# SBUF layout: TensorE's operands on multiples of 2048 bytes, the small tiles behind them

### Which function is being tuned?

```python
w = softmax(weight)                      # 8 heads x 7 taps
x = sum_k w[h, k] * x_padded[b, s + k]   # 4 x 4096 x 192, padded in front
x = x.reshape(16384, 192)
h = x @ moe_w_in                         # 192 -> 2048
x = np.maximum(h, 0.0) ** 2 @ moe_w_out  # 2048 -> 192
h = x @ moe2_w_in
return np.maximum(0.01 * h, h) @ moe2_w_out
```

### Which lines change?

A tile `to_line` of 480 float32 in each partition, which nothing reads or writes, goes ahead of all others. `inp`, `act`, the `g` tiles, the tiles of the sums and `conv` move up to directly behind `zeros`, and the small tiles of the taps, `ident`, `diag` and the raw inputs come behind them. No instruction, operand, size or wait is changed.

```diff
+LINE = 512
...
+        sb("to_line", [P, LINE - 32])
         win_hi = [sb(f"win_hi{m}", [P, PAIRS, UNITS, P], F32R) for m in (A, B)]
         win_lo = [sb(f"win_lo{m}", [P, PAIRS, UNITS, P], F32R) for m in (A, B)]
...
         zeros = sb("zeros", [P, TILE], F32R)
+        inp = [sb(f"inp{i}", [P, 2, UNITS, TILE], F32R) for i in range(2)]
+
+        act = sb("act", [P, ACT_RING, TILE])
+        g = sb("g", [P, RING, TILE])
+        g_hi = sb("g_hi", [P, RING, TILE], F32R)
+        g_lo = sb("g_lo", [P, RING, TILE], F32R)
+
+        sum_low = sb("sum_low", [P, TILE])
+        rest_low = sb("rest_low", [P, TILE])
+        rest_both = sb("rest_both", [P, TILE])
+        rest_swapped = sb("rest_swapped", [P, TILE])
+        y = [sb(f"y{m}", [P, TILE]) for m in (A, B)]
+        y_rest = [sb(f"y_rest{m}", [P, TILE]) for m in (A, B)]
+
+        conv = sb("conv", [P, TILE])
+        conv_rest = sb("conv_rest", [P, HALF])
         tap_zero = sb("tap_zero", [P, 1])
         tap_unused = sb("tap_unused", [P, 1])
...
         x_raw = sb("x_raw", [P, width])
         x_raw_rest = sb("x_raw_rest", [P, TAPS - 1 + HALF])
-        conv = sb("conv", [P, TILE])
-        conv_rest = sb("conv_rest", [P, HALF])
...
-        inp = [sb(f"inp{i}", [P, 2, UNITS, TILE], F32R) for i in range(2)]
...
```

### What did one profiled run look like?

The page is one execution under the profiler, slowest core; times in us unless marked ns, Lnnn a source line. Parts: engine busy times, 40 slices in busy tenths (PEclk is TensorE's granted clock), DMA queues, the critical chain, the costliest instruction groups (busy, mean ns, idle before and its releaser), DMA issues.

```text
span 2287.9 us, 52806 instructions
## 1 busy us (share of the span) xinstructions
PE 2278.4 (100%) x19486; PEld 1891.6 (83%) x19486; DVE 1807.4 (79%) x2923; ACT 1454.9 (64%) x2565; POOL 1.7 (0%) x9
## 2 busy tenths in 40 slices
PE   9999999999999999999999999999999999999999
PEld 7888888888888888888888888888888888888887
DVE  8977888778887778877788777887778877788876
ACT  7766666666666666666666666666666666666665
POOL 0000000000000000000000000000000000000000
PEclk9999999999999999999999999999999999999999
DMA  3101101011000110001100011011010010110100
GB/s 121 47 24 32 32 14 28 23 32 32 16 25 23 32 32 16 25 23 32 32 16 25 23 32 32 16 26 32 23 32 22 24 28 23 32 32 14 28 16 24
DMA packets 37157, 65.39 MB, mean 29 GB/s; under 512 B 4496, under 2 KB 8464, under 8 KB 37136
## 3 DMA queue, kind: packets, MB, share of 16 engines
q1 hardware_dynamic: 36848, 64.83, 10.6%
q10 hardware_dynamic: 288, 0.28, 0.0%
HBM read 19.21 MB, written 12.58 MB: 14 GB/s over the span
## 4 chain that ended last, share of the span: by engine, by line
PE 99%; ACT 0%; DMA 0%; DVE 0%; ACTq 0%; issue 0%
PE h_ps L256 45%; PE y_ps L256 30%; PE rest_ps L256 20%; PE h_ps L257 2%; PE y_ps L257 1%; PE rest_ps L257 1%; DMA x_raw_first<-x_first 0%; PE rest_ps L322 0%; ACT act L405 0%; ACT rest_low L453 0%; DVE rest_both L708 0%; DVE y_rest L722 0%; ACTq L56 0%; ACT rest_swapped L464 0%; ACT sum_low L457 0%
## 5 line engine op out<-in xcount | busy, mean ns | idle before, releaser
L256 PE MATMUL h_ps<-inp,win_hi 64*128 64x512 f32 x3072 | 1040.4, 392 | 1.0 <-ACT act L405 1.0
L257 PE MATMUL h_ps<-inp,win_hi 64*128 64x512 f32 x3072 | 1040.4, 392 | 0.0
L413 ACT ACTIVATE g_hi<-g 128x512 fp32r<-128x512 f32 x1024 | 636.0, 632 | 337.2 <-DVE g L694 165.2
L405 ACT ACTIVATE act<-h_ps 128x512 f32<-128x512 f32 x1024 | 554.8, 594 | 404.0 <-PE h_ps L257 396.4
L256 PE MATMUL y_ps<-g_hi,wout 64*128 64x512 f32 x2048 | 802.1, 392 | 0.0
L257 PE MATMUL y_ps<-g_hi,wout 64*128 64x512 f32 x2048 | 802.0, 392 | 0.0
L699 DVE TENSOR_TENSOR g_lo<-g,g_hi 128x512 fp32r<-128x512 f32 x1024 | 688.1, 690 | 133.3 <-ACT g_hi L413 92.0
L256 PEld LDWEIGHTS h_ps<-inp,win_hi 64*128 64x128 f32 x3072 | 564.3, 184 | 121.9 <-issue 1.5
L256 PE MATMUL h_ps<-inp,win_lo 64*128 64x512 f32 x1536 | 601.2, 392 | 0.0
L257 PE MATMUL h_ps<-inp,win_lo 64*128 64x512 f32 x1536 | 601.2, 392 | 0.0
L257 PEld LDWEIGHTS h_ps<-inp,win_hi 64*128 64x128 f32 x3072 | 564.3, 184 | 0.2
(11 more groups left out here) (64 smaller groups left out, 2248.7 us busy)
## 6 DMA issues: line engine op xcount, KB each, us to landing
inp<-inp SPq DMA_DIRECT2D x126, 256.0 KB, 3.8
x_raw<-x_tiles SPq DMA_DIRECT2D x32, 259.0 KB, 3.2
out_tiles<-y SPq DMA_DIRECT2D x32, 256.0 KB, 2.0
out_tiles<-y_rest SPq DMA_DIRECT2D x32, 128.0 KB, 2.3
x_raw_rest<-x_rest SPq DMA_DIRECT2D x31, 131.0 KB, 3.0
stage_in<-w_in_a SPq DMA_DIRECT2D x4, 384.0 KB, 4.0
stage_out<-w_out_a SPq DMA_DIRECT2D x4, 384.0 KB, 4.2
stage_in<-w_in_b SPq DMA_DIRECT2D x4, 384.0 KB, 4.1
```

The lines of the kernel that those rows point to most:

```text
L256: nc.tensor.matmul(banks[0][:, :], left[0], right[0], start=start, stop=stop)
L257: return nc.tensor.matmul(banks[1][:, :], left[1], right[1], start=start, stop=stop)
L405: nc.scalar.activation(act[:, c % ACT_RING, :], h_ps[c % RING][:, :], ACT.Relu if m == A else ACT.Copy).then_inc(h_emptied, 1)
L413: nc.scalar.activation(g_hi[:, c % RING, :], g[:, c % RING, :], ACT.Copy).then_inc(g_hi_ready, 1)
```

### How long did it take before?

| | |
|---|---|
| median of 3 runs | 2292.45 us (2289.66 to 2292.8) |
| the profiled execution | 2290.16 us, span 2287.9 us |
| PE busy | 2278.4 us, 100% of the span, 19486 matmuls |
| PEld (weight loads) busy | 1891.6 us, 83%, 19486 loads, 184 ns each |
| DVE busy | 1807.4 us, 79% |
| ACT busy | 1454.9 us, 64% |
| DMA, mean | 29 GB/s |

### Did it help?

The kernel now needs 2.8% less time.

The kernel after the change took 2226.51 us (median of 4 runs, 2225.56 to 2228.02), against 2292.62 us for the one before beside it: a ratio of 0.9715, with a 95% interval of 0.9698 to 0.9732.

A forecast was written before the change was run, and what follows sets the result against it. The prediction took TensorE's matmul pace alone to bound the kernel and the surplus per pair to be fixed, so 2292 plus 0. It predicted 2291 us, 8 times in 10 between 2265 and 2300.

The forecast's parts named there:

- TensorE's pace alone sets the time: Whole kernel: matmuls are 99% of the chain that ended last, so the change acts only through the pitch of pairs.
- one nanosecond a pair is worth some 10 us: All matmul pairs: one nanosecond a pair would give 2282 us, against 2292 with no gain.
- Some 20 ns of each pair are not streaming: Steady pairs of `down` and `up`: 234 and 233 ns against 213 needed at 2.4 GHz, about 195 us in all.
- they are a fixed cost, not one of the address: Each matmul pair: the 20 ns look like a limit outside the array, fixed for each pair; likeliest sum 2292 plus 0.
- the surplus does not show at the lower clock: Pairs of zeros at the lower clock: four take 1.70 us, 425 ns each, just the streaming, so the 20 ns are hidden.
- The products of zeros lie at another place than the streams: `zeros` lies at another distance from a multiple of 2048 than `inp` and `g`, yet its pairs come every 230 ns.
- Only one slice of the weights in four crosses a multiple of 2048: Weight slices lie 512 bytes apart, so one in four crosses, yet the pitch is even; counted against an address cost.
- If crossing a line were the whole 20 ns: Streamed rows of 2048 bytes, each crossing one multiple of 2048: without that cost the time would be about 2100 us.
- The strongest way to slower: Tiles at one phase make weight loads, streams and other engines' writes collide: 2 ns more a pair, 2312 us; slower 0.12.

### Why was the prediction wrong?

The main cause of the gain, shown by the runs: while TensorE streams one row of 2048 bytes it loads the weights of the next pair, and the pitch of the pairs (the time from the start of one to the start of the next) depends on the distance in SBUF between those weights and that stream. Before, the streams stood 32 bytes further past a multiple of 512 than the weights, and a pair took 233.3 ns; the new layout puts both at the same place, and a pair takes 226.6 ns. With 9739 pairs, one after the other, these 6.7 ns are the 65 us.

Point by point:

- *TensorE's pace alone sets the time, and one nanosecond a pair is worth some 10 us.* Right. 6.7 ns became a span shorter by 64.2 us, and the share of the chain is 99% as before.
- *Some 20 ns of each pair are not streaming, and they are a fixed cost, not one of the address.* This is the step that failed. A third of it hangs on the layout: 233.3 has become 226.6 ns, of which some 213 are streaming (an estimate: half of the 427 ns that a pair takes at half the clock). The other 13 ns stayed in each of the eight layouts measured. The reason given was that the surplus does not show at the lower clock, where pairs of zeros come every 427 ns in both kernels; that does not tell a cost of addresses from a fixed one. (That this is the lower clock is itself read from the pitch: the trace has no record of the granted clock before 4.3 us.)
- *The products of zeros lie at another place than the streams, and their pitch is the same; so the place does not matter.* The rows could not carry this. Those products read weights and stream from one tile, at the good distance in both kernels, and the few of them that were read still take about 230 ns each, most likely because the pace had not settled: behind a stall the kernel after the change also needs nine pairs at 231 ns before it runs at 227. In the kernel with all tiles 32 bytes on, steps of 227 ns set in at the fourth of these products, by the trace's start times, and go on in `up`; so the zeros can run at the fast pitch as well.
- *Only one slice of the weights in four crosses a multiple of 2048, and the pitch is even; so crossing costs nothing.* True, but it was the wrong question. With nothing moved to a multiple of 2048 and only the new order of the tiles, every streamed row crosses one, and the kernel takes 2225.66 us; with the streams on multiples of 2048 and the weights left 128 bytes past one, it takes 2282.18 us. With every tile 32 bytes past such a multiple it is as fast as after the change, 2227.65 us. The alignment that gave the change its shape is not what pays.
- *If crossing a line were the whole 20 ns, the time would be 2100 us; one nanosecond a pair would give 2282.* The gain of 6.7 ns lies between the two, and outside the range that was stated. No row of before could give this size, as its steady stretch shows a single distance.
- *The strongest way to slower is that all tiles begin at the same phase and collide, for 2312 us.* The sign was the other way round. It is the same phase that is fast, and 32 bytes between weights and streams that are slow: with the streams alone moved by 32 bytes the time is 2292.57 us.

That it is the weights against the stream, and not against the tiles that ScalarE and VectorE write, rests on three findings. With `act`, `g` and the tiles of the sums left as after the change, and only the streams `inp`, `g_hi` and `g_lo` moved by 32 bytes, the gain was gone, at 2292.57 us. With only `wout`, the weights of `down`, moved by 32 bytes, pairs that read `win` alone, the weights of `up`, keep 227 ns and pairs that read `wout` take 233 ns in the same phase, for 2264.09 us in all. And the pitch is the same whether those engines work or not. At the end of both kernels there is a stretch in which they are idle (columns: PE, PEld, DVE, ACT and GpSimd, then the granted clock and the DMA share), with two pairs of the timeline behind it, nine steps apart. Before:

```profile
2279.40:2281.85 2.45, 2.45 (x24) 2.05 (x22) 0.00 (x0) 0.00 (x0) 0.00 (x0) 1.00 0.00 0
2279.59 0.39 PE L256 MATMUL y_ps<-g_lo,wout 64*128 64x512 f32 x1
...
2281.69 0.39 PE L256 MATMUL y_ps<-g_hi,wout 64*128 64x512 f32 x1
```

After:

```profile
2215.25:2217.60 2.35, 2.35 (x24) 1.96 (x22) 0.00 (x0) 0.00 (x0) 0.00 (x0) 1.00 0.00 0
2215.39 0.39 PE L255 MATMUL y_ps<-g_lo,wout 64*128 64x512 f32 x1
...
2217.43 0.39 PE L255 MATMUL y_ps<-g_hi,wout 64*128 64x512 f32 x1
```

The nine steps take 2.10 us before and 2.04 us after, 233 and 227 ns each, as everywhere else, with no DMA at work either. So no write of another engine and no transfer is needed for the slow pace.

A rival was that TensorE falls into one of several paces by the timing of its start and keeps it. The trace after the change speaks against it: the pairs lose their pace at 46 us, where one load of weights starts 0.15 us late and ten steps take 234 ns on average, and find 227 ns again by themselves; and each kernel comes back to its own pitch behind its last stall of about 1 us, which lies between 52 and 56 us.

The page "SBUF — State Buffer" of the Trainium skill says, in the section "SBUF: two separate sides", that PE never waits on anyone there. As far as the other engines go, the trace agrees: the pitch of 233 ns before and 227 ns after is the same with them idle. The page "TensorE: Matmul & The Clock Gate" of the Trainium skill gives PE, in the section "Step-by-step: what each phase is for", two independent read ports, one for the stream and one for the weights. The runs do not bear out full independence of these two: between the kernels at 226.6 and at 233.3 ns no instruction differs, only where the tiles lie.

What in the memory makes the two reads meet is not shown by any run. Nor is the set of good distances: multiples of 512 are good, 32 bytes past one gave 233.3 ns, 32 bytes short of one (for `wout` alone) 233, 128 bytes short 232.3 ns, and others were not tried.

### What carries over to other kernels?

Where matmuls run back to back and each loads its own weights, it can pay to put the tiles that are loaded and the tiles that are streamed at the same place past a multiple of 512 bytes, as here, with float32 weights in slices of 512 bytes and streams of 2048 (other sizes were not tried); small tiles allocated between them are enough to shift one against the other by 32 bytes and cost 3% here. An absolute alignment is not needed and, for one of the two alone, brought nothing or nearly nothing. When the pitch of the busiest engine exceeds what its columns need, read the addresses of both operands beside the trace before calling the surplus fixed, and take the pitch from the steady part, not from the first pairs after a stall.

### What did the runs show of the hardware?

- The pitch of a pair of 64-row matmuls over 512 columns at the clock's upper level took three steady means by layout alone: 226.6, 232.3 and 233.3 ns. In the first 4 us, ahead of the trace's first record of the granted clock, it was 427 ns in both layouts, as at the lower level of 1.2 GHz.
- At a distance of 128 bytes the pitch is not even: by the trace's start times it runs through a cycle of seven pairs, from 228 to 241 ns, which keeps no step with the tiles that are read. At a distance of 0 or 32 bytes every step stays within a few nanoseconds of the mean.
- A stall of about 1 us costs more than itself: after the one that ends at 15.9 us, the kernel after the change needed a step of 307 ns and nine of 231 ns before the fast pitch came back. With the new order alone, and with all tiles 32 bytes on, only two steps, of 233 and 231 ns, followed the first long one.
- The pitch did not depend on what ScalarE and VectorE did. By the trace's start times the steps in which neither of them (nor GpSimd) ran took on average 233.4 ns before (831 steps) and 226.7 ns after (1039), against means of 233.3 and 226.7 ns.
